# One product per block for gate logits and turned rows, and gates applied to stored rows on GpSimd

### What is the reference?

```python
x = attn_out.transpose(0, 2, 1, 3).reshape(B * S, H * D)      # 3072 x 384
h = np.maximum(x @ w_in, 0.0)                                 # d_ff 2048
x = (h * h @ w_out).astype(np.float32)                        # called x1 in the kernel
logits = x @ w_gate                                           # 3072 x 8
expert_idx = np.argmax(logits, axis=1)
probs = np.exp(logits - logits.max(-1, keepdims=True))
probs /= probs.sum(-1, keepdims=True) + 1e-09
gate_w = probs[np.arange(N), expert_idx]
for e in range(E):
    mask = expert_idx == e
    h = np.maximum(x[mask] @ w1[e], 0.0)
    out[mask] = gate_w[mask, None] * (h @ w2[e])
```

### What does the change do?

Identity and gate weights stand side by side in one tile, `turner`, of 128 + 3 x 8 = 152 columns. One fp32 matmul for each block and part of x1T (12 for each chunk) gives the turned part and, in the 24 columns behind it, the part's products with all three parts of the gate weights; VectorE adds up the three that belong together. The steps move: products, sums and ScalarE's copies go to steps 2 to 5, the choice to 6, the ranks and the exponentials to 7, gates and places to 8. ScalarE's copies no longer apply the gate, except in the last chunk; GpSimd multiplies the four blocks of rows (128 x 1536) by their gates. Behind the dense layer, the 12 products of the last chunk go to four banks.

```diff
+TURN = 128 + KD * NE
-    LG = AUX[:, DM:DM + B * NE].rearrange("p (b e) -> p b e", b=B)
+    LG = logits[:, :, :]
+    def own_logits(bank):
+        return bank[:, 0:KD * (TURN + NE)].rearrange("p (m n) -> p n m", m=KD)[:, 128:128 + NE, :]
...  # GpSimd
+        def scale_rows(t):
+            pool.wait_ge(gate_done, t + 1)
+            pool.wait_ge(x1_done, B * t + B)
+            pool.tensor_tensor(x1[:, :, :], x1[:, :, :], gate[:, :].unsqueeze(2).broadcast_to([128, B, DM]),
+                               ALU.mult).then_inc(x1_scaled, 1)
...  # ScalarE
-        def turned(t, b, rows=x1, bank=AUX):
-            act.wait_ge(turn_done, B * t + b + 1)
+        def turned(t, b):
+            act.wait_ge(lg_done, B * t + b + 1)
             if b == 0:
-                act.wait_ge(gate_done, t + 1)
-                if t < NCH - 1:
-                    act.wait_ge(x1_out, 16 * t + 16)
-            act.activation(rows[:, b, :], bank[:, 0:DM], ACT.Copy, scale=gate[:, b:b + 1]).then_inc(x1_done, 1)
+                act.wait_ge(x1_out, 16 * t + 16)
+            act.activation(x1[:, b, :].rearrange("p (m n) -> p m n", m=KD), turned_rows(AUX), ACT.Copy).then_inc(x1_done, 1)
...  # VectorE
+        def sum_logits(t, b, bank=AUX):
+            dve.wait_ge(turn_done, B * t + b + 1)
+            dve.tensor_reduce(logits[:, b, :], own_logits(bank), AX.X, ALU.add).then_inc(lg_done, 1)
...
-            if dt >= 1 and f == 4:
+            if dt >= 1 and 2 <= f < 2 + B:
+                sum_logits(dt - 1, f - 2)
+            if dt >= 1 and f == 6:
                 choose(dt - 1)
-            if dt >= 1 and f == 6:
+            if dt >= 1 and f == 8:
                 gates(dt - 1)
                 places(dt - 1)
...
+        for b in range(B):
+            sum_logits(NCH - 1, b, turn_bank[b])
         choose(NCH - 1)
...  # TensorE
-        def gate_logits(t, b):
+        def turn(t, b):
             if b == 0:
                 pe.wait_ge(x1T_done, KD * t + KD)
                 after(pe, placed, t)
+            after(pe, x1_done, B * t + b)
             for m in range(KD):
-                last = pe.matmul(AUX[:, DM + NE * b:DM + NE * (b + 1)], x1T[:, m, C * b:C * (b + 1)], wg[:, m, :],
-                                 start=m == 0, stop=m == KD - 1)
-            last.then_inc(lg_done, 1)
+                last = pe.matmul(AUX[:, TURN * m:TURN * (m + 1)], x1T[:, m, C * b:C * (b + 1)], turner[:, :],
+                                 start=True, stop=True)
+            last.then_inc(turn_done, 1)
+        def last_turn():
+            pe.wait_ge(relu_done, NF1 * NCH)
+            pe.wait_ge(y_copied, 4 * NCH)
+            for m in range(KD):
+                pe.wait_ge(x1T_done, KD * (NCH - 1) + m + 1)
+                for b in range(B):
+                    made = pe.matmul(turn_bank[b][:, TURN * m:TURN * (m + 1)], x1T[:, m, C * b:C * (b + 1)],
+                                     turner[:, :], start=True, stop=True)
+                    if m == KD - 1:
+                        made.then_inc(turn_done, 1)
-        def turn(t, b, bank=AUX):
-            if bank is AUX:
-                pe.wait_ge(placed, t + 1)
-                after(pe, x1_done, B * t + b)
-            for m in range(KD):
-                last = pe.transpose(bank[:, 128 * m:128 * (m + 1)], x1T[:, m, C * b:C * (b + 1)], ident[:, :])
-            last.then_inc(turn_done, 1)
...
-            if dt >= 1 and f in (2, 3):
-                for b in range(2 * f - 4, 2 * f - 2):
-                    gate_logits(dt - 1, b)
-            if dt >= 1 and f == 5:
+            if dt >= 1 and 2 <= f < 2 + B:
+                turn(dt - 1, f - 2)
+            if dt >= 1 and f == 7:
                 ranks(dt - 1)
-            if dt >= 1 and 7 <= f < 7 + B:
-                turn(dt - 1, f - 7)
...
-        last.then_inc(lg_done, B)
+        last_turn()
         stay_awake(3)
-        pe.wait_ge(relu_done, NF1 * NCH)
-        for b in range(2):
-            turn(NCH - 1, b, turn_bank[b])
         ranks(NCH - 1)
-        for b in range(2, B):
-            turn(NCH - 1, b, turn_bank[b])
-        stay_awake(10)
+        stay_awake(14)
         lists()
```

More of the change, by code:

```diff
@@ L83, in dense_tiles @@
             h_l=[sb(f"h_l{p}", [128, TILE], F32R) for p in range(2)],
-            x1T=sb("x1T", [128, KD, TILE]), x1=sb("x1", [128, B, DM]), wg=sb("wg", [128, KD, NE]),
+            x1T=sb("x1T", [128, KD, TILE]), x1=sb("x1", [128, B, DM]), logits=sb("logits", [128, B, NE]),
             upper=sb("upper", [128, 128], F32R), ones=sb("ones_sq", [128, 128], F32R), back=sb("back", [128, NE]),
@@ L112, in front @@
 def front(nc, ctx, block, banks, routed, delta, dense, late, experts, kT_in, qT_in, k_in, v_in, beta_in, w_raw, w_gate, w1, w2, w_scratch, x1_scratch,
-          ident, ids, control):
+          turner, ids, control):
     def sb(name, shape, dt=F32):
@@ L125, in sem @@
         return ctx.enter_context(nc.semaphore(name))
-    ring, x_raw, x_h, x_l, relu, h2, h_h, h_l, x1T, x1, wg = (dense[n] for n in (
-        "ring", "x_raw", "x_h", "x_l", "relu", "h2", "h_h", "h_l", "x1T", "x1", "wg"))
+    ring, x_raw, x_h, x_l, relu, h2, h_h, h_l, x1T, x1, logits = (dense[n] for n in (
+        "ring", "x_raw", "x_h", "x_l", "relu", "h2", "h_h", "h_l", "x1T", "x1", "logits"))
+    ident = turner[:, 0:128]
     w_pair = [buf[:, :, :].rearrange("p a n -> p (a n)")[:, 0:4 * DM].rearrange("p (i w m) -> p i w m", i=2, w=2)[:, i]
@@ L161, in front @@
         "up_done", "relu_done", "hh_done", "hl_done", "down_done"))
-    acc_done, x1T_done, x1_done, x1_out, lg_done = (sem(x) for x in (
-        "acc_done", "x1T_done", "x1_done", "x1_out", "lg_done"))
+    acc_done, x1T_done, x1_done, x1_scaled, x1_out, lg_done = (sem(x) for x in (
+        "acc_done", "x1T_done", "x1_done", "x1_scaled", "x1_out", "lg_done"))
     r_consts, r_step, sh_done, exp_done, picked_done, ranked, gate_done, placed = (sem(x) for x in (
@@ L185, in front @@
     halves = ((w1, slice(0, W1)), (w2, slice(W1, WE)))
-    LG = AUX[:, DM:DM + B * NE].rearrange("p (b e) -> p b e", b=B)
-    RK = AUX[:, DM + B * NE:DM + 2 * B * NE]
-    ADD = AUX[:, DM + 2 * B * NE:DM + 2 * B * NE + NE]
+    LG = logits[:, :, :]
+    RK = AUX[:, TURN * KD:TURN * KD + B * NE]
+    ADD = AUX[:, TURN * KD + B * NE:TURN * KD + B * NE + NE]
     LIST = ACC[0][:, 0:NS]
@@ L222, in block_freed, with turned_rows @@
                 engine.wait_ge(down_done, (NF1 - 1) * (n // NF1) + n % NF1 + 1)
+    def turned_rows(bank):
+        return bank[:, 0:TURN * KD].rearrange("p (m n) -> p m n", m=KD)[:, :, 0:128]
+    def own_logits(bank):
+        return bank[:, 0:KD * (TURN + NE)].rearrange("p (m n) -> p n m", m=KD)[:, 128:128 + NE, :]
     def weights_stored(engine, f):
@@ L274, in store_x1 @@
         def store_x1(t, rows):
-            sp.wait_ge(x1_done, B * t + B)
+            if t < NCH - 1:
+                sp.wait_ge(x1_scaled, t + 1)
+            else:
+                sp.wait_ge(x1_done, B * t + B)
             sp.dma_start(x1_scratch[0:NT, :].rearrange("(b t p) m -> t p b m", b=B, p=128)[t],
@@ L294, in _ @@
             load_pair(f)
-        sp.dma_start(wg[:, :, :], w_gate).then_inc(wg_in, 16)
+        sp.dma_start(turner[:, 128:TURN].rearrange("p (m e) -> p m e", m=KD), w_gate).then_inc(wg_in, 16)
         sp.wait_ge(zero_done, 1)
@@ L355, in _ @@
         pool.memset(zero, 0.0).then_inc(zero_done, 1)
-        pool.memset(ident[:, :], 0.0).then_inc(ident_done, 1)
+        pool.memset(ident, 0.0).then_inc(ident_done, 1)
         pool.wait_ge(ident_done, 1)
-        pool.affine_select(out=ident[:, :], in_=ident[:, :], compare_op=ALU.not_equal, fill=1.0, base=0,
+        pool.affine_select(out=ident, in_=ident, compare_op=ALU.not_equal, fill=1.0, base=0,
                            pattern=[[-1, 128]], channel_multiplier=1).then_inc(ident_done, 1)
@@ L383, in expert_lo @@
                 last.then_inc(lo_done, 1)
-        for i in range(2 * WE // PART):
+        def scale_rows(t):
[3 more added lines that the diff above has]
+                               ALU.mult).then_inc(x1_scaled, 1)
+        for t in range(NCH - 2):
+            scale_rows(t)
+        for i in range(WE // PART):
+            expert_lo(i)
+        scale_rows(NCH - 2)
+        for i in range(WE // PART, 2 * WE // PART):
             expert_lo(i)
@@ L500, in sums, with last_turned @@
                 act.activation(x1T[:, m, :], ACC[m][:, :], ACT.Copy).then_inc(x1T_done, 1)
-        def turned(t, b, rows=x1, bank=AUX):
-            act.wait_ge(turn_done, B * t + b + 1)
+        def turned(t, b):
+            act.wait_ge(lg_done, B * t + b + 1)
             if b == 0:
-                act.wait_ge(gate_done, t + 1)
-                if t < NCH - 1:
-                    act.wait_ge(x1_out, 16 * t + 16)
-            act.activation(rows[:, b, :], bank[:, 0:DM], ACT.Copy, scale=gate[:, b:b + 1]).then_inc(x1_done, 1)
+                act.wait_ge(x1_out, 16 * t + 16)
```

(27 more changed lines are left out.)

### What does the profiler show before the change?

The page is one execution under the profiler, slowest core; times in us unless marked ns, Lnnn a source line. Parts: engine busy times, 40 slices in busy tenths (PEclk is TensorE's granted clock), DMA queues, the critical chain, the costliest instruction groups (busy, mean ns, idle before and its releaser), DMA issues.

```text
span 952.0 us, 27195 instructions
## 1 busy us (share of the span) xinstructions
PE 909.0 (95%) x10970; PEld 777.4 (82%) x10971; DVE 457.2 (48%) x948; ACT 421.6 (44%) x753; POOL 194.0 (20%) x146
## 2 busy tenths in 40 slices
PE   4688999999999899999999999999999999999998
PEld 4677777888888688878888887887898989898987
DVE  6999578645864568456822143161223223232221
ACT  4125745654475436553634365722333232233332
POOL 3000000000000000000000023417667641476311
PEclk9689999999999999999999999979999999999999
DMA  8009757654755357534553586507667642462100
GB/s 326 4 9 344 301 191 236 232 180 139 242 180 180 133 155 276 178 134 143 176 180 125 176 315 225 189 33 274 206 202 294 224 161 112 150 249 76 65 24 6
DMA packets 33153, 167.66 MB, mean 176 GB/s; under 512 B 4862, under 2 KB 8100, under 8 KB 27170
## 3 DMA queue, kind: packets, MB, share of 16 engines
q1 hardware_dynamic: 26402, 136.47, 40.3%
q0 software_dynamic: 6560, 29.70, 8.8%
q10 hardware_dynamic: 96, 0.10, 0.0%
HBM read 143.04 MB, written 23.40 MB: 175 GB/s over the span
## 4 chain that ended last, share of the span: by engine, by line
PE 87%; DVE 7%; issue 2%; ACT 1%; DMA 1%; POOL 1%; ACTq 0%; DVEq 0%; POOLq 0%
PE HP L1237 7%; PE ACC L1250 7%; PE HP L1239 6%; PE HP L1238 6%; PE ACC L1251 6%; PE ACC L1252 6%; PE HP L1624 4%; PE ACC L1655 4%; PE ACC L1656 4%; PE ACC L1657 4%; PE HP L1626 4%; PE HP L1625 4%; PE P L1115 3%; PE P L1635 3%; PE AUX L1263 1%
## 5 line engine op out<-in xcount | busy, mean ns | idle before, releaser
L381 POOL TENSOR_TENSOR we_l<-raw_e,we_h 128x768 fp32r<-128x768 f32 x16 | 29.7, 1871 | 583.8 <-ACT we_h L520 583.8
L486 ACT ACTIVATE relu<-HP 128x512 f32<-128x512 f32 x96 | 57.4, 598 | 203.6 <-PE HP L1239 203.6
L802 DVE TENSOR_TENSOR h_l<-h,h_h 128x512 fp32r<-128x512 f32 x96 | 66.4, 691 | 152.9 <-ACT h_h L494 152.9
L1237 PE MATMUL HP<-x_h,ring 128*128 128x512 f32 x288 | 118.1, 410 | 1.7 <-DVE x_l L795 1.7
L1250 PE MATMUL ACC<-h_h,ring 128*128 128x512 f32 x288 | 117.0, 406 | 2.8 <-DVE h_l L802 2.8
L1239 PE MATMUL HP<-x_l,ring 128*128 128x512 f32 x288 | 113.2, 393 | 0.0
L1238 PE MATMUL HP<-x_h,ring 128*128 128x512 f32 x288 | 112.9, 392 | 0.0
L1251 PE MATMUL ACC<-h_h,ring 128*128 128x512 f32 x288 | 112.6, 391 | 0.0
L1252 PE MATMUL ACC<-h_l,ring 128*128 128x512 f32 x288 | 112.6, 391 | 0.0
L1466 POOL TENSOR_TENSOR we_l<-raw_e,we_h 128x1536 fp32r<-128x1536 f32 (+2 forms) x24 | 84.0, 3523 | 20.5 <-DMA we_h<-in_w 20.1
L1568 DVE TENSOR_TENSOR hT_l<-P,hT_h 128x512 fp32r<-128x512 f32 x60 | 38.7, 686 | 95.7 <-ACT hT_h L1517 92.0
(11 more groups left out here) (224 smaller groups left out, 1743.5 us busy)
## 6 DMA issues: line engine op xcount, KB each, us to landing
ring<-w_scratch SPq DMA_DIRECT2D x80, 768.0 KB, 4.4
raw_e<-in_w SPq DMA_DIRECT2D x16, 1536.0 KB, 7.1
w_scratch<-ring SPq DMA_DIRECT2D x16, 768.0 KB, 4.6
we_h<-in_w POOLq DMA_DIRECT2D x6, 1536.0 KB, 9.3
kT<-in_kT SPq DMA_DIRECT2D x6, 1024.0 KB, 7.8
kk<-in_k SPq DMA_DIRECT2D x6, 1024.0 KB, 6.9
qT<-in_qT SPq DMA_DIRECT2D x6, 1024.0 KB, 7.2
we_h<-in_w POOLq DMA_DIRECT2D x6, 1024.0 KB, 6.3
```

What stands on the lines that cost most here:

```text
L1237: pe.matmul(HP[n % 2][:, :], win_h[:, cols], x_h[:, k, :], start=k == 0, stop=False)
```

### How long did it take before?

| what | value |
|---|---|
| time, median of 3 runs | 951.38 us (950.99 to 952.17) |
| the profiled execution's own time, and its span | 953.72 us, 952.0 us |
| TensorE busy | 909.0 us, 95% of the span |
| VectorE, ScalarE, GpSimd busy | 48%, 44%, 20% |
| chain of work that ended last | PE 87%, DVE 7%, issue 2%, ACT 1% |
| stretch 180 to 250 us (routing of chunk 0, attention slots): PE, DVE, ACT busy | 69.81, 38.39, 35.35 us of 70.00 |
| stretch 622 to 641 us (routing of the last chunk): PE busy, granted clock | 17.07 us of 19.00, 0.79 |

### What was expected?

TensorE was taken to bound the stretch from 180 us, busy 69.81 of 70.00 us. From 951.4 us, less 2.3 for the product's saving, plus 0.6 behind the dense layer, came about 949.6 us, range 946 to 952.5.

### Did it help?

Run time went up by 0.79%.

| | before | after |
|---|---|---|
| time, median of ten runs each, same chips | 951.77 us (947.24 to 954.73) | 958.62 us (956.32 to 960.89) |
| ratio | 1 | 1.0079, 95% interval 1.006 to 1.0098 |
| the profiled execution's own time, span | 953.72, 952.0 us | 959.39, 957.7 us |
| TensorE busy | 909.0 us, 95% | 899.9 us, 94% |
| GpSimd busy | 194.0 us | 207.2 us |

What follows compares the result with a forecast made beforehand.

Steps and rivals of the forecast that it cites:

- The step that failed: Stretch bound by TensorE: work moved between other engines costs nothing while ahead of TensorE; GpSimd's multiplication ready before the store.
- The slack of VectorE: From 180 us: VectorE busy about half the time; new chain over its sums one step long, over 2 us slack.
- The product's price: Each of five chunks: 24 fp32 records of 0.135 us, 3.24 us, plus four returns to fp32r, 3.6 us.
- the saving: TensorE, five chunks: 3.96 us removed against 3.6 added, 1.8 us saved; 2.8 if records have no overhead beyond columns.
- the 0.09 us added for each return to fp32r: TensorE in each chunk: four returns to fp32r at 0.09 us raise the product from 3.24 to 3.6 us.
- Behind the dense layer: Last chunk, where nothing hides: 24 records take 0.4 us more, VectorE's last sum of logits 0.2; 0.6 us back.
- The strongest rival to the forecast: TensorE's product: weight loads of 0.11 us unhidden, record 0.245, chunk 6.2, kernel about 965 us; chance of slower 0.13.

### Why was the prediction wrong?

The kernel was forecast at 949.6 us, 0.2% faster, in a range of 946 to 952.5; it took 958.62 us, 0.8% slower than before. The main cause is GpSimd's multiplication of the stored rows by their gates, about 10 us: with it left out the kernel takes 948.47 us (ratio 0.9975 to the kernel before), with ScalarE doing it 951.0 us (ratio 0.9996), with GpSimd doing it 1.0079.

- **The step that failed** was that work moved between the other engines costs nothing as long as it keeps ahead of TensorE, and with it that GpSimd's multiplication is free when it is ready before the store; it stood in the sum with nothing, and it cost 10 us. The multiplication was ready in time: it ran from 219.78 to 222.53 us, long before its store. But its cost is not its own lateness. While it ran, an operation of VectorE on 128 x 32 elements, whose two operands both lie in SBUF, took 2.57 us instead of 0.19, in all five chunks. Idle time was counted engine by engine, and whether one engine's instruction can stop another's was not asked. By the rule in the Trainium skill, SBUF — State Buffer, section "SBUF: two separate sides", GpSimd and VectorE share a pair of ports as an exclusive lock for a whole instruction, against VectorE operations with two SBUF inputs among others, these only where the GpSimd instruction reads SBUF. The traces agree, with 2.57 us against 0.19 in this kernel, and with two operations that read one input from PSUM and kept their 1.29 us beside a running multiplication. Such a meeting stood in the trace of the kernel before: 1.78 us instead of 0.19 for an operation of the same size, beside a GpSimd subtraction, with a wait of 0.7 us of TensorE's behind it.
- **Why it reached TensorE**: the stall of 2.4 us stood directly ahead of the attention's masked scores, which VectorE makes and TensorE needs soon after. TensorE waited 1.8 us for them in four chunks, 7.2 us, and 3.1 us for VectorE's next right sides, where 1.6 us remain without the multiplication. In the fifth chunk it added 1.1 us of wait for the low part of the activations. Together that is 9.8 us. With the multiplication started 2.5 us later, behind the masked scores, the 7.2 us were gone, the wait for the right sides rose to 4.1 us, and the kernel took 952.52 us (ratio 1.0027). Put into the old kernel at step 10, the same multiplication held up VectorE by 0.9 us in each of three chunks, by 1.2 us in the fifth and not at all in the fourth, among work with slack, and cost nothing that can be measured (ratio 1.0016, 0.999 to 1.0041).
- **The slack of VectorE** was read from its share of busy time, about half. At the masked scores that is not what counts: before the change TensorE's next use of them, at 223.04 us, stood 0.8 us behind their end at 222.20 us. The computation of the places was moved directly ahead of them: with the multiplication left out, TensorE does not wait for the masked scores, but waits about 0.5 us for the right sides in three chunks, 1.6 us, where it waited for none before. That is the share of the other changes in this stretch, as far as waits show it.
- **The product's price** was forecast at 3.6 us a chunk and is 3.1 us; the saving is 0.84 us a chunk, 4.2 us in five, where the sum had 2.3 us (1.8 to 2.8). Records of the product start 0.13 us apart, as forecast, and six of them are already the whole 0.78 us of a block: the 0.09 us added for each return to fp32r had no cost of its own.
- **Beside the last dense chunk** ScalarE's copies now stand ahead of its expert casts, which puts GpSimd's subtractions onto VectorE's making of the low part of the activations (1.83 us instead of 0.69, four times). TensorE's wait for that part rose from 1.4 to 4.1 us (3.0 us without the multiplication). With the casts first again this stretch is 2.2 us shorter in the trace; the median fell from 948.47 to 947.19 us, but the ratios, 0.9975 and 0.9976, don't tell the two apart. That it costs about 2 us is seen in a trace and not shown by times.
- **Behind the dense layer** 0.6 us more was forecast, and about 1.1 us came. From the last sums to the list of rows the changed kernel takes 16.51 us (629.83 to 646.34 us), and the four variants that share its end take 16.49 to 16.52. The old end took 15.41 us in the old kernel with the multiplication, and in both traces the granted clock was 1.00 for the first 12 us. In the profiled execution of the kernel before it took 16.28 us (624.87 to 641.15), but there the clock was 0.60 and 0.55 for 8 of them. VectorE's four sums of logits now stand one behind the other ahead of the choice and take 1.0 us (633.48 to 634.47), where 0.2 us were counted for the last.
- **The strongest rival to the forecast**, fp32 weight loads that don't hide behind the streamed columns and a record of 0.245 us, did not happen: a record costs 0.13 us.

Of the product's saving of 4.2 us little is left even without the multiplication: 0.25% by the ratio (0.02 to 0.47%), 2.4 us. By the traces it should be nothing: the waits for the right sides and for the low part of the activations are 1.6 us each longer than before, and the end is 1.1 us longer, together 4.3 us. Waits for nothing that the profile shows also differ, 4.0 us in the kernel before and 2.8 us without the multiplication, and the times are not fine enough to settle that account; it stays open.

### What carries over to other kernels?

Before work is moved to GpSimd, ask what VectorE runs at that moment and where its operands lie: here every tensor-by-tensor operation of VectorE with both inputs in SBUF that began under one of GpSimd's ended only after it, so what such an instruction costs is up to its length ahead of whatever waits for VectorE. Look for it in the trace you start from: one operation that is many times longer than its like, and ends with a GpSimd operation, tells of it before anything is moved. When such an instruction starts by itself, on a semaphore, choose its start as carefully as its order; here 2.5 us of delay were worth 5 us. And a share of busy time doesn't tell slack: read the distance between the end of what an engine makes and its first use, in the stretch where something is to be added.

### What did the runs show of the hardware?

- A tensor-by-tensor operation of VectorE with both inputs in SBUF that meets a running GpSimd tensor-by-tensor operation is finished only after that one: 0.19 us became 2.57, 0.33 became 1.25, 0.69 became 1.83 and 1.22 became 2.02, and they ended 0.04, 0.2, 0.5 and 1.1 us behind GpSimd's end, the longer the operation the later, as if nearly all of their work were done after it. In the traces of the kernel before, the changed one, the one with the later start and the old one with the multiplication, 20 such operations began under a GpSimd operation with more than their own length of it left, and each took at least 2.7 times its usual time; 107 with one input in PSUM did so too, and none took over 1.06 times.
- Operations of VectorE with a tensor and scalars were held up as well, in the kernel before: one of 128 x 32 elements took 1.61 us instead of 0.18 beside GpSimd's subtractions (574.99 us), and four of 128 x 128 took 4.21 us instead of 1.10 (618.93 and 623.67 us).
- A multiplication of 128 x 1536 fp32 elements takes GpSimd 2.75 us.
- An fp32 matmul of 128 rows and 152 columns costs 0.26 us (two records of 0.13), one of 8 columns 0.22 us (two of 0.11), and a transposition of 128 columns 0.11 us. So 144 more columns cost 0.04 us a product here.
- The Trainium skill, FP8 and Floating Point Precision, section "TensorE Precision Notes", tells of true fp32 as four passes through the array. The 0.26 us agree: 152 columns at the 0.44 ns a column of the fp32r matmuls are 0.067 us, four times that 0.27 us. A product of 8 columns took 0.22 us, where four passes over its columns are 0.014 us, so at that width something else sets the price.
